# Turning the decay logits half a unit further ahead in a fused linear-attention and expert kernel

## The edit

The turn of f for unit n + 3 comes after the turn of q in unit n, where before the turn of f for n + 2 opened unit n. ScalarE's exp follows it there, and the addition of one (den) is apart from exp, after the ln and exp of unit n + 2. The first units (n < 4) keep the old order beside it. SyncE issues the f of unit n + 1 right behind k, q and v of unit n, ahead of the store and chunk, and each chunk one unit later.

```diff
+        def behind(n):
+            return isinstance(n, int) and n < B
+        def ahead(n):
+            return not isinstance(n, int) or B - 1 <= n < NT - 3
...
+            load(B, "f")
             for n in range(B, NT):
-                load(n, "fkqv")
+                load(n, "kqv")
+                if n + 1 < NT:
+                    load(n + 1, "f")
                 if n > B:
                     store_x(n - B - 1)
-                for m in chunks_of(n):
-                    load_chunk(m)
+                if n > B:
+                    for m in chunks_of(n - 1):
+                        load_chunk(m)
+            for m in chunks_of(NT - 1):
+                load_chunk(m)
...
                 act.activation(e_x[:, :], fT_ps, ACT.Exp, scale=-1.0).then_inc(exp_done, 1)
+
+            def add_one(n):
                 act.wait_ge(exp_done, n + 1)
...
             for n in range(2):
                 exp(n)
+                add_one(n)
                 decays(n)
...
             def unit(n, tt, b, more):
-                if more:
+                if behind(n):
                     exp(n + 2)
+                    add_one(n + 2)
                 if more_state(tt):
...
                     act.copy(kn[:, :], kn_ps).then_inc(kn_copied, 1)
+                if ahead(n):
+                    exp(n + 3)
...
                 if more:
                     decays(n + 2)
+                if ahead(n):
+                    add_one(n + 3)
                 if not opening:
                     chunks_round(n, tt, b)
                     y_out(n, b)
...
                 i = b % 2
-                if more:
+                if behind(n):
                     turn_f(n + 2, tt + b // 2, (b + 2) % B)
...
                 if more or b < B - 1:
                     turn_q(n + 1, tt + (b + 1) // B, (b + 1) % B)
+                if ahead(n):
+                    turn_f(n + 3, tt + (b + 3) // B, (b + 3) % B)
                 if start_of(n) >= 1:
                     turn_y(n - 1, 1 - i)
```

## The program it belongs to

```python
# attention: q, k, v, f_logit are (4, 8, 768, 48)
f = 1.0 / (1.0 + np.exp(-f_logit))
for t in range(S):
    state = f[:, :, t, :, None] * state + np.einsum('bhd,bhe->bhde', k[:, :, t], v[:, :, t])
    y[:, :, t] = np.einsum('bhd,bhde->bhe', q[:, :, t], state)
# x = y as (3072, 384) rows
# experts: each token goes to one of 8 experts, 384 tokens each, by greedy choice on x @ w_gate
out[mask] = np.maximum(x[mask] @ w1[e], 0.0) @ w2[e]
# last network, on all rows
h = x @ w_in
return (h * np.clip(h + 3.0, 0.0, 6.0) / 6.0) @ w_out
```

## Where the time went without the edit

| | |
|---|---|
| time, median of 3 runs | 822.5 us (822.42 to 822.59) |
| the profiled execution: its own time, its span | 822.51 us, 820.7 us |
| PE, PEld busy | 796.5 us (97%), 762.9 us (93%) |
| DVE, ACT, POOL busy | 355.8, 317.8, 329.4 us |
| chain of waits that ended last | PE 94%, DVE 3%, DMA 1% |
| one attention unit in the middle (84.72 to 91.23 us): length, PE busy, DVE, ACT, POOL | 6.51, 6.51, 5.32, 4.63, 5.42 us |
| the same unit: granted clock, rate of the transfers | 1.00, 193 GB/s |
| f_in, k_in, q_in, v_in: median from issue to landing | 4.9, 5.3, 5.7, 4.6 us |

### Its profile

One profiled execution on the slowest core, in us unless ns is written; L12 is line 12 of the kernel. 1 busy time (PEld: TensorE's weight loads), 2 busy tenths in 40 slices (PEclk: granted clock), 3 DMA queues, 4 the chain that ended last, 5 costly groups with the idle time before them and its releaser, 6 DMA issues.

```text
span 820.7 us, 15030 instructions
## 1 busy us (share of the span) xinstructions
PE 796.5 (97%) x5785; PEld 762.9 (93%) x5785; DVE 355.8 (43%) x653; ACT 317.8 (39%) x626; POOL 329.4 (40%) x247
## 2 busy tenths in 40 slices
PE   7999999985999999999999999999999999999996
PEld 6888888844999999999999999999999999999996
DVE  7888888555243314323332333243224323331432
ACT  4666777612143314323332333143223323331332
POOL 3678888956144116322602440153216024401001
PEclk9999999998999999999999999999999999999999
DMA  9999999643112012210221030122102210200000
GB/s 152 175 202 193 190 197 190 156 165 107 31 55 100 30 30 78 78 58 0 77 77 58 11 142 10 48 77 77 54 3 77 77 58 0 77 0 30 1 1 29
DMA packets 126801, 64.97 MB, mean 79 GB/s; under 512 B 102448, under 2 KB 119856, under 8 KB 126768
## 3 DMA queue, kind: packets, MB, share of 16 engines
q1 hardware_dynamic: 123696, 55.09, 30.1%
q0 software_dynamic: 3072, 9.44, 3.6%
HBM read 55.07 MB, written 9.44 MB: 79 GB/s over the span
## 4 chain that ended last, share of the span: by engine, by line
PE 94%; DVE 3%; issue 1%; DMA 1%; POOL 0%; ACT 0%; POOLq 0%; DVEq 0%; ACTq 0%
PE psum L1714 24%; PE psum L1716 24%; PE psum L1715 24%; PE psum L1438 4%; PE psum L1498 3%; PE psum L1525 3%; PE psum L1480 2%; PE psum L1541 2%; PE psum L1534 1%; PE psum L1509 1%; PE psum L1725 1%; PE psum L1433 1%; PE psum L1630 0%; DMA f_in<-in_f_logit_dram 0%; DMA xs<-x_rows,ids 0%
## 5 line engine op out<-in xcount | busy, mean ns | idle before, releaser
L1418 DVE SCALAR_TENSOR_TENSOR psum<-rg,psum 128x384 f32<-128x384 f32 x128 | 72.0, 563 | 153.5 <-ACT rg L987 153.5
L987 ACT ACTIVATE rg<-psum,three 128x384 f32<-128x384 f32 x128 | 74.5, 582 | 151.9 <-PE psum L1716 151.9
L1714 PE MATMUL psum<-yh,w_high 128*128 128x384 f32 x384 | 129.7, 338 | 0.1
L1714 PE MATMUL psum<-w_high,gh 128*128 128x384 f32 x384 | 128.4, 334 | 0.3 <-DVE gl L1421 0.3
L1716 PE MATMUL psum<-yh,w_low 128*128 128x384 f32 x384 | 128.4, 334 | 0.0
L1715 PE MATMUL psum<-yl,w_high 128*128 128x384 f32 x384 | 128.3, 334 | 0.0
L1716 PE MATMUL psum<-w_high,gl 128*128 128x384 f32 x384 | 128.3, 334 | 0.0
L1715 PE MATMUL psum<-w_low,gh 128*128 128x384 f32 x384 | 128.3, 334 | 0.0
L806 POOL DMA_INDIRECT out_dram<-ys,ids x24 | 24.0, 1001 | 247.2 <-ACT ys L1001 242.3
L1405 DVE SCALAR_TENSOR_TENSOR hl<-psum,hh 128x384 fp32r<-128x384 f32 x64 | 35.7, 558 | 164.8 <-ACT hh L974 142.4
L1421 DVE SCALAR_TENSOR_TENSOR gl<-psum,gh 128x384 fp32r<-128x384 f32 x128 | 71.4, 557 | 72.5 <-ACT gh L991 72.5
(11 more groups left out here) (194 smaller groups left out, 1503.4 us busy)
## 6 DMA issues: line engine op xcount, KB each, us to landing
raw<-in_moe_w_dram SPq DMA_DIRECT2D x15, 1536.0 KB, 6.6
f_in<-in_f_logit_dram SPq DMA_DIRECT2D x24, 192.0 KB, 4.9
k_in<-in_k_dram SPq DMA_DIRECT2D x24, 192.0 KB, 5.3
q_in<-in_q_dram SPq DMA_DIRECT2D x24, 192.0 KB, 5.7
v_in<-in_v_dram SPq DMA_DIRECT2D x24, 192.0 KB, 4.6
x_rows<-x_nat SPq DMA_DIRECT2D x24, 192.0 KB, 3.9
raw<-in_moe_w_in_dram SPq DMA_DIRECT2D x12, 256.0 KB, 4.2
raw<-in_moe_w_out_dram SPq DMA_DIRECT2D x12, 256.0 KB, 3.2
```

The costliest lines, as they stand in the source:

```text
L987: act.activation(rg[:, j % 2, :], banks[j % 3][:, 0:CAP], ACT.Relu, bias=three[:, 0:1]).then_inc(r_done, 1)
L1418: dve.scalar_tensor_tensor(out=bank, in0=rg[:, j % 2, :], scalar=6.0, in1=bank, op0=ALU.min, op1=ALU.mult).then_inc(gg_done, 1)
L1714: pe.matmul(bank, high, rhs_high, start=start, stop=False)
```

## Measured

New time over old: 0.9969, so close to no change.

| | before | after |
|---|---|---|
| time, median of 8 runs each | 822.46 us (822.14 to 824.07) | 820.23 us (819.93 to 820.85) |
| ratio, 95% interval | | 0.9969 (0.9960 to 0.9978) |
| span of the profiled execution | 820.7 us | 818.6 us |
| one attention unit in the middle | 6.51 us | 6.36 us |

A forecast was written before the change was run, and what follows sets the result against it. The prediction took the attention to be bound by TensorE, busy for all 6.51 us of a middle unit. 18 units (n = 3 to 20), each 0.15 us shorter, made 2.7 us: 819.8 us, range 818.7 to 821.6.

The forecast's parts named there:

- earlier exps and decays are worth nothing by themselves: Middle attention units: TensorE is busy for all 6.51 us, other engines at most 5.42, so starting these sooner gains nothing.
- the gap goes because f joins turns of its own kind: TensorE: f between q's turn and turn_y costs about 0.44 us, not 0.59, saving 0.15 in each of 18 units.
- the transfers have room: SyncE's queue: f issued right behind v leaves 2 to 3 us sooner, is needed 3 sooner, lands in about 4.9.
- half a us idle: GpSimd in units of 6.36 us: the nearest to full of the other engines, with this much time left.
- in the tail I expect nothing more: End of attention: the product at 154.29 us waits for VectorE's mask, grow and scaling; an earlier exp doesn't shorten that.

## Afterwards

### Why the prediction was right, and where it was off

The kernel got faster, from 822.46 to 820.23 us, where 819.8 had been forecast. The main cause is where the four turns of f stand in TensorE's stream. Alone at the opening of a unit, between products of other weight shapes, they took 0.59 us from their first load to the next product's; in the run of k's and q's turns and turn_y they take 0.44. In the list of a unit's products the weight tile changes its shape once less. Each of the 18 units whose f moved is 0.15 us shorter for it (6.36 us against 6.51), 2.7 us in all, and TensorE is busy throughout these units. 0.5 us of it was lost again on the way to the end of the attention, as told below.

Point by point:

- The step "earlier exps and decays are worth nothing by themselves" held. With f's turn moved but ScalarE's exp put back the kernel took 820.45 us, the same.
- The step "the gap goes because f joins turns of its own kind" held. With f behind turn_y, still in that run, it took 820.08 us and units of 6.36. With f among products of other shapes later in the unit, and the exp out of the way, units took 6.64 us and the kernel 824.73. So f was tried at four places, and together they show a count that the prediction did not make: the time goes with the number of changes of the weight tile's shape in a unit (4, 4, 5 and 6 for 6.36, 6.36, 6.51 and 6.64 us), 0.13 to 0.15 us for each. The change from 128 x 64 to 128 x 48 costs nothing and is not counted.
- The step "the transfers have room" held, with little to spare. By the rows that it used, f was to leave at 87.6 us, to land 4.9 us later and to be wanted at 93.5 (3.6 us sooner than before, where the prediction says 3), which left some 1.1 us. Measured in a middle unit it was 1.24 us. The room also rests on the change of the transfers' order. The new order alone, in the kernel before, gave 822.47 us, nothing. But the new place of f without it gave 839.19 us: f went out behind a chunk that waits for GpSimd, TensorE waited for it 13 times, 12.2 us in all, and one unit at the end took 11.88 us, half of the excess at the lower clock. And with only the chunks back in their old unit it took 821.90, because f came late in two early units (6.84 and 7.90 us). Even in the changed kernel it came so late in two units that they took 0.17 and 0.15 us more; I had given these nothing. The cause is the backlog of the early units: with each chunk issued one unit later still (and the last grow moved) no f was late.
- GpSimd had been given "half a us idle" in a unit of 6.36 us. By its busy time of 5.42 us it is 0.94. Nothing in the sum hangs on it.
- The step "in the tail I expect nothing more" is the one that was off, by 0.46 us. I had read that grow runs straight behind the mask there, and took its duration as fixed. It went from 1.49 to 1.94 us, because GpSimd's decay, which starts first, now went on for 0.85 us beside it and not for 0.40; with the decay held back until grow was done it took 1.22. The unit went from 5.41 to 5.87 us. It is a matter of some tenths in when the two start: with f behind turn_y the overlap was 0.53 us and the unit took 5.54.

What was forecast as -2.7 us is -2.70 + 0.32 (two late f) + 0.46 (unit 21) - 0.25 (the head reached unit 3 sooner) = -2.17 us. The head is scatter as far as the runs tell: unit 3 started between 32.16 and 32.77 us in the profiled executions of all these kernels.

Not settled: why late f's cost 0.3 us in one execution and 1.4 us in another of the same early code. And the gap itself is shown by where it stands and by its count, not by its mechanism. The Trainium skill (TensorE: Matmul & The Clock Gate, Step-by-step: what each phase is for) says that TensorE loads weights ahead of running products when the row groups don't conflict or the load goes to the background weight buffer; the trace agrees in that loads mostly follow without a gap (turn_y's first load starts at 86.31 us, while f's products run until 86.58), but no run here shows what fails at a change of shape.

### What to carry to other kernels

On an engine that is busy throughout, moving an operation can shorten it though nothing is removed: read the start of each group of weight loads against the next, count where the weight tile changes its shape, and put full-size turns together with others of their kind, here for 0.15 us a unit. Check what the moved operation is fed by and what waits behind it in another engine's program: with the transfers left in their order the same move ended 17 us above the kernel before, and a later place cost 14 us because ScalarE's exp stood in line ahead of other work. When timing shifts between VectorE and GpSimd, do not carry durations over; they depend on what runs beside them and on which of the two started first.

### What the runs showed of the hardware

- Groups of fp32 products with different weight shapes cost extra where they meet: a unit has 4, 5 or 6 such places in the kernels here and takes 6.36, 6.51 or 6.64 us, where the change from 128 x 64 to 128 x 48, which shows no loss, is not counted. Four 128 x 128 turns took 0.44 us in a run of their kind, 0.59 at the opening of a unit, and 0.73 between a 128 x 64 and a 128 x 48 group (1.19 us from 90.04 to 91.23, less the 0.46 of the two without f).
- A VectorE scan of 128 x 516 with both inputs in SBUF took 1.22 us alone and 1.49, 1.69, 1.94 and 2.32 where a GpSimd operation that reads SBUF had started before it and went on for 0.40, 0.61, 0.85 and 1.23 us. A GpSimd operation that started during the scan was stretched instead, a copy from 0.19 us to 1.01; in the kernel before the scan took 1.22 to 1.25 us beside such ones in the middle units. The scan's median over the units from 26 to 166 us went from 1.22 us before the change to 1.63 after, because decay then mostly started first, without cost where TensorE set the pace. This fits the Trainium skill (SBUF — State Buffer, Who interferes with whom), by which a VectorE instruction with two SBUF inputs contends with a GpSimd instruction that reads SBUF; the trace agrees, 1.94 us beside it and 1.22 with GpSimd held back.
- In a queue of transfers issued without pauses, the third issue behind a chunk took mostly 2.1 to 2.8 us and the others mostly 0.4 to 1.1, up to about 100 us and whichever tensor it was for (q before the change, v after, f where f was put third).
- After TensorE had stood 3.23 us for f, the same eight products took 1.87 us instead of 1.04 and the rest of the unit went at the same slow pace, at a granted clock of 0.50 from 159.3 to 166.0 us. The unit took 6.42 us more than in the changed kernel, twice the wait. The clock also fell to 0.50 after a wait of 1.87 us in an earlier unit. The Trainium skill (TensorE: Matmul & The Clock Gate, HAM oscillation — how this bites in real kernels) describes kernels in which TensorE's waits for a DMA bring the lower clock to the products behind them; the trace agrees, with a granted clock of 0.74 over the 13 us that hold the wait.
